# Passage between two phases: first x and W' high parts by GpSimd instead of ScalarE, and another order of the work on four engines

### What does this kernel compute?

```python
def _attn_ref(q, k, v, p):                      # 8 x 8 heads, 576 tokens, 64 wide; p has 32 rows
    ...
    p_packed = sm_attn(p, k, v)                 # softmax(p k^T / 8) v
    out = sm_attn(q, p_packed, p_packed)        # softmax(q packed^T / 8) packed
def _moe_ref(x, w_in, w_out, a, b):             # 4608 x 512, 512 x 2048, 2048 x 512
    h = x @ w_in
    h2 = h * h
    h3 = h2 * h
    P = a[0] + a[1] * h + a[2] * h2 + a[3] * h3
    Q = 1.0 + np.abs(b[0]) * np.abs(h) + np.abs(b[1]) * h2
    g = P / (Q + 1e-06)
    return (g @ w_out).astype(np.float32)
# reference(): _attn_ref, its heads laid side by side, _moe_ref, then _moe2_ref (a second layer)
```

### Which lines change?

The high parts of the first x and of the W' blocks 0, 1 and 2 are copied by GpSimd, between its items of the last two groups, and no longer by ScalarE. On TensorE `features(1)` moves behind `pack(last)` and no longer has a wait of its own ahead of it. On ScalarE the first reciprocal goes ahead of `second_terms(last - 1)` and the first half of job b ahead of both. On VectorE the first numerator and the first g go ahead of the low parts of block 1, which now stand behind `second_sums(last - 1)`; `back(0)` goes ahead of `numerator(1)`. The first `outputs` waits for the last copy out of each pair of PSUM banks where it first writes them, not for both in front. Two buffers of the rational phase change places.

```diff
@@ -510,10 +510,9 @@
         pe.wait_ge(exp1_ready, GROUPS)
         features(pe, 0)
         scores_of_q(pe, last - 1)
-        pe.wait_ge(wp_act_out, 2 * b - 1)
-        features(pe, 1)
         last_block(pe, b, 0)
         pack(pe, last)
+        features(pe, 1)
         turn_packed(pe, last)
         last_block(pe, b, 1)
         last_block(pe, c, 0)
@@ -602,29 +601,25 @@
         a, b, c, d, e, f = range(job_at(last), JOBS)
         second_terms(act, last - 2)
         last_pair_to_sbuf(act, last)
-        early["x_hi"](act, 0)
-        early["block_hi"](act, 0)
         qT_to_sbuf(act, last)
         first_terms(act, last)
         packT_to_sbuf(act, last - 1)
         job_to_sbuf(act, a, 0)
         job_to_sbuf(act, a, 1)
-        early["block_hi"](act, 1)
         early["head"](act, 0)
+        job_to_sbuf(act, b, 0)
+        early["reciprocal"](act, 0)
         second_terms(act, last - 1)
-        job_to_sbuf(act, b, 0)
         packT_to_sbuf(act, last)
         job_to_sbuf(act, b, 1)
         act.wait_ge(probs1T_ready, GROUPS)
         early["head"](act, 1)
         job_to_sbuf(act, c, 0)
-        early["reciprocal"](act, 0)
         early["reciprocal"](act, 1)
         job_to_sbuf(act, c, 1)
         early["head"](act, 2)
         job_to_sbuf(act, d, 0)
         job_to_sbuf(act, d, 1)
-        early["block_hi"](act, 2)
         job_to_sbuf(act, e, 0)
         job_to_sbuf(act, e, 1)
         second_terms(act, last)
@@ -729,16 +724,16 @@
         turn_probs1(dve, last)
         turn_probs2(dve, last - 2)
         scores2_maxima(dve, last - 1)
-        early["block_lo"](dve, 1)
         inverse_sum1(dve, last)
         normalized_pack(dve, last)
+        early["numerator"](dve, 0)
         second_sums(dve, last - 1)
-        early["numerator"](dve, 0)
+        early["high"](dve, 0)
+        early["block_lo"](dve, 1)
         turn_probs2(dve, last - 1)
         scores2_maxima(dve, last)
-        early["high"](dve, 0)
+        early["back"](dve, 0)
         early["numerator"](dve, 1)
-        early["back"](dve, 0)
         early["numerator"](dve, 2)
         early["rest"](dve, 0)
         early["high"](dve, 1)
@@ -754,7 +749,7 @@
         early["high"](dve, 2)
         early["back"](dve, 2)
 
-    def gpsimd(pool, step, den_ready):
+    def gpsimd(pool, early, den_ready):
 
         pool.memset(ident[:, :], 0.0).then_inc(consts, 1)
         pool.wait_ge(consts, 1)
@@ -788,7 +783,7 @@
             pool.wait_ge(w_hi_done, n + 1)
             pool.tensor_tensor(low, w_arrived(n), high.bitcast(F32), ALU.subtract).then_inc(w_lo_done, 1)
 
-        for i in range(GROUPS):
+        for i in range(GROUPS - 1):
             if i >= 2:
                 normalized_probs2(pool, i - 2)
             if i >= 1:
@@ -797,15 +792,21 @@
                 weights_low(pool, n)
             if i >= 1:
                 shifted_scores2(pool, i - 1)
-        step(pool, 0)
-        pool.wait_ge(den_ready, 1)
+        early["x_hi"](pool)
+        early["block_hi"](pool, 0)
+        normalized_probs2(pool, GROUPS - 3)
+        packT_low(pool, GROUPS - 2)
+        early["step"](pool, 0)
+        shifted_scores2(pool, GROUPS - 2)
+        early["block_hi"](pool, 1)
+        normalized_probs2(pool, GROUPS - 2)
         packT_low(pool, GROUPS - 1)
-        normalized_probs2(pool, GROUPS - 2)
-        step(pool, 1)
+        early["step"](pool, 1)
         shifted_scores2(pool, GROUPS - 1)
-        step(pool, 2)
+        early["block_hi"](pool, 2)
+        early["step"](pool, 2)
         normalized_probs2(pool, GROUPS - 1)
-        step(pool, 3)
+        early["step"](pool, 3)
 
     return dict(sync=sync, tensor=tensor, scalar=scalar, vector=vector, gpsimd=gpsimd,
                 a2_stored=a2_stored, wp_stored=wp_stored, wp_act_out=wp_act_out, stores_of=stores_of,
@@ -831,8 +832,8 @@
     vec = lambda name, i, dt=F32: sb(name, [P, 2, CHUNK], vec_at + i * STRIP, dt)
     h_abs = vec("h_abs", 0)
     den = [vec(f"den{i}", at) for i, at in enumerate((1, 7, 2))]
-    rec = [vec(f"rec{i}", at) for i, at in enumerate((4, 3))]
-    num = [vec(f"num{i}", at) for i, at in enumerate((6, 5, 8, 9))]
+    rec = [vec(f"rec{i}", at) for i, at in enumerate((5, 3))]
+    num = [vec(f"num{i}", at) for i, at in enumerate((6, 4, 8, 9))]
     g_hi = [vec(f"g_hi{i}", at, F32R) for i, at in enumerate((10, 11, 13))]
     g_lo = [vec("g_lo0", 12, F32R), sb("g_lo1", [P, 2, CHUNK], x_at[1] + 2 * STRIP, F32R)]
     y_out_at = x_at[1] + 3 * STRIP
@@ -987,6 +988,8 @@
         q, f2 = s // FP, s % FP
         pe.wait_ge(g_lo_ready, s + 1)
         for n in range(KT):
+            if s == 0 and n % 2 == 0:
+                pe.wait_ge(attention["wp_act_out"], 2 * JOBS - 1 + n // 2)
             if f2 == 0 and n % 2 == 0:
                 wait_for(pe, y_out_act, 2 * (q - 1) + n // 2 + 1)
             cols = slice(n * P, (n + 1) * P)
@@ -1006,8 +1009,6 @@
                 next_h(pe)
             if s < LAG:
                 continue
-            if s == LAG:
-                pe.wait_ge(attention["wp_act_out"], 2 * JOBS)
             outputs(pe, s - LAG)
 
     def split_x_hi(act, q):
@@ -1015,13 +1016,18 @@
         wait_for(act, h_done, FP * (q - 1))
         act.activation(x_hi[q % 2][:, :, :], x_raw(q), ACT.Copy).then_inc(x_hi_ready, 1)
 
+    def first_x_hi(pool):
+        pool.wait_ge(x_in[0], 32)
+        pool.tensor_copy(x_hi[0][:, :, :], x_raw(0)).then_inc(x_hi_ready, 1)
+
     def split_block_hi(act, bt, n, k):
         act.wait_ge(block_in[n], 16 * (bt + 1))
         act.activation(wp_hi[n][:, k, :], block_raw(n)[:, k, :], ACT.Copy).then_inc(block_hi_ready, 1)
 
-    def first_block_hi(act, n):
+    def first_block_hi(pool, n):
+        pool.wait_ge(block_in[n], 16)
         for k in range(HEAD_TILES):
-            split_block_hi(act, 0, n, k)
+            pool.tensor_copy(wp_hi[n][:, k, :], block_raw(n)[:, k, :]).then_inc(block_hi_ready, 1)
 
     def magnitudes(act):
         act.wait_ge(coef_in, 96)
@@ -1164,13 +1170,13 @@
             step_vector(dve, s)
             extras_vector(dve, s, slice_lo)
 
-    early_scalar = dict(x_hi=split_x_hi, block_hi=first_block_hi, head=head_scalar, reciprocal=reciprocal_scalar)
+    early_scalar = dict(head=head_scalar, reciprocal=reciprocal_scalar)
     early_vector = dict(x_lo=split_x_lo, block_lo=first_block_lo, numerator=numerator, high=high_part, back=times_back,
                         rest=remainder, low=low_part)
     return dict(sync=sync, tensor=tensor, scalar=scalar, vector=vector, gpsimd=gpsimd,
                 coefficients=coefficients, first_loads=(first_chunk, first_block, second_block, last_blocks),
                 features=features, coefficients_in=coefficients_in, magnitudes=magnitudes, biases=biases,
-                early_scalar=early_scalar, early_vector=early_vector, early_gpsimd=step_gpsimd, den_ready=den_ready, store_y=store_y,
+                early_scalar=early_scalar, early_vector=early_vector, early_gpsimd=dict(step=step_gpsimd, x_hi=first_x_hi, block_hi=first_block_hi), den_ready=den_ready, store_y=store_y,
                 y_to_sbuf_act=y_to_sbuf_act, ring_at=ring_at, vec_at=vec_at,
                 y_out=y_out, stats_at=x_at[0], coef_in=coef_in, x1_at=x_at[1], win2_at=win2_at, h_done=h_done, y_stored=y_stored,
                 y_done=y_done, g_lo_ready=g_lo_ready, slice_lo_ready=slice_lo_ready, y_out_act=y_out_act, num3_ready=num3_ready)
```

### Where does the old version spend its time?

One profiled execution on the slowest core, in us unless ns is written; L12 is line 12 of the kernel. 1 busy time (PEld: TensorE's weight loads), 2 busy tenths in 40 slices (PEclk: granted clock), 3 DMA queues, 4 the chain that ended last, 5 costly groups with the idle time before them and its releaser, 6 DMA issues.

```text
span 1163.7 us, 22820 instructions
## 1 busy us (share of the span) xinstructions
PE 1117.4 (96%) x8480; PEld 999.4 (86%) x8480; DVE 1006.0 (86%) x1634; ACT 877.2 (75%) x1370; POOL 448.3 (39%) x332
## 2 busy tenths in 40 slices
PE   5788889999999999999999999999999999999998
PEld 3455559999999999999999999998788888888887
DVE  6987889999999999999999999998767676776771
ACT  4677898888888888888888888866756666675673
POOL 3755543343343433433434334345524334343200
PEclk9989999999999999999999999999999999999999
DMA  9999963210212122112121121121453635445441
GB/s 340 375 357 405 352 238 104 85 40 29 86 49 76 33 64 86 39 46 69 50 76 50 47 86 40 57 74 57 145 177 127 193 118 180 144 149 170 130 157 46
DMA packets 94544, 149.69 MB, mean 129 GB/s; under 512 B 10992, under 2 KB 58096, under 8 KB 94448
## 3 DMA queue, kind: packets, MB, share of 16 engines
q1 hardware_dynamic: 94448, 148.41, 37.9%
HBM read 91.23 MB, written 57.15 MB: 128 GB/s over the span
## 4 chain that ended last, share of the span: by engine, by line
PE 87%; DVE 5%; ACT 3%; issue 2%; DMA 2%; POOL 0%; SPq 0%; DVEq 0%; ACTq 0%; POOLq 0%
PE ps_y L73 12%; PE ps_y L75 12%; PE ps_y L74 11%; PE ps_h L73 6%; PE ps_h L75 6%; PE ps_h L74 6%; PE ps_o L75 5%; PE ps_o L74 5%; PE ps_o L73 5%; PE ps_h L1562 4%; PE ps_h L1564 4%; PE ps_h L1563 4%; PE ps_turn L395 2%; PE ps_s L412 1%; PE ps_s L467 1%
## 5 line engine op out<-in xcount | busy, mean ns | idle before, releaser
L1088 POOL TENSOR_TENSOR den<-den,h_abs 128x576 f32<-128x576 f32 x128 | 224.2, 1752 | 380.8 <-ACT den L1041 380.8
L73 PE MATMUL ps_y<-g_hi,wout_hi 128*128 128x288 f32 x1024 | 303.2, 296 | 1.6 <-ACT wp_out L579 1.6
L74 PE MATMUL ps_y<-g_lo,wout_hi 128*128 128x288 f32 x1024 | 302.1, 295 | 0.0
L75 PE MATMUL ps_y<-g_hi,wout_lo 128*128 128x288 f32 x1024 | 301.1, 294 | 0.0
L73 PEld LDWEIGHTS ps_y<-g_hi,wout_hi 128*128 128x128 f32 x1024 | 191.8, 187 | 1.9 <-ACT wp_out L579 1.9
L75 PEld LDWEIGHTS ps_y<-g_hi,wout_lo 128*128 128x128 f32 x1024 | 192.9, 188 | 0.0
L74 PEld LDWEIGHTS ps_y<-g_lo,wout_hi 128*128 128x128 f32 x1024 | 192.1, 188 | 0.0
L73 PE MATMUL ps_h<-x_hi,wp_hi 128*128 128x288 f32 x512 | 152.7, 298 | 1.2 <-DVE wp_lo L1103 1.1
L74 PE MATMUL ps_h<-x_lo,wp_hi 128*128 128x288 f32 x512 | 151.4, 296 | 0.0
L75 PE MATMUL ps_h<-x_hi,wp_lo 128*128 128x288 f32 x512 | 150.8, 295 | 0.0
L1035 ACT ACTIVATE h_abs<-ps_h 128x576 f32<-128x576 f32 x128 | 83.3, 651 | 82.8 <-PE ps_h L75 82.6
(11 more groups left out here) (174 smaller groups left out, 2490.0 us busy)
## 6 DMA issues: line engine op xcount, KB each, us to landing
wp_scratch<-wp_out SPq DMA_DIRECT2D x32, 512.0 KB, 6.9
wp_lo<-wp_scratch SPq DMA_DIRECT2D x32, 512.0 KB, 4.2
c_scratch<-terms SPq DMA_DIRECT2D x32, 512.0 KB, 2.8
c_raw<-c_scratch SPq DMA_DIRECT2D x32, 512.0 KB, 4.4
k_main<-in_k SPq DMA_DIRECT2D x16, 576.0 KB, 8.7
q_main<-in_q SPq DMA_DIRECT2D x16, 576.0 KB, 8.2
v_main<-in_v SPq DMA_DIRECT2D x16, 576.0 KB, 7.8
y_scratch<-y_out SPq DMA_DIRECT2D x16, 576.0 KB, 3.3
```

The source lines that it names most:

```text
L73: pe.matmul(out, lh, rh, start=first, stop=False)
L74: pe.matmul(out, lh, rl, start=False, stop=False)
L75: return pe.matmul(out, ll, rh, start=False, stop=last)
L1088: pool.tensor_tensor(den[s % 3][:, :, :], den[s % 3][:, :, :], h_abs[:, :, :], ALU.mult)\
```

### How long did it take before?

| what | value |
|---|---|
| time, median of three | 1162.5 us (1161.58 to 1165.7) |
| the profiled execution's own time | 1165.48 us |
| its span in the profile | 1163.7 us |
| TensorE matmul busy | 1117.4 us, 96% |
| VectorE busy | 1006.0 us, 86% |
| ScalarE busy | 877.2 us, 75% |
| GpSimd busy | 448.3 us, 39% |
| TensorE in 150 to 180 us | 24.26 of 30 us |
| ScalarE in 150 to 180 us | 28.04 of 30 us |
| VectorE in 150 to 180 us | 26.74 of 30 us |
| TensorE in 200 to 220 us | 20.00 of 20 us, VectorE 19.86, ScalarE 17.75 |

### What was expected?

TensorE is full from 185 us, so only that stretch's start counts; before it, ScalarE's and then VectorE's lists decide. Of 2.5 us gained, 0.5 us is kept: 1162.5 - 0.5 = 1162.0 us, range 1159.3 to 1164.8 us.

### Did it help?

New time over old: 1.0031, so close to no change.

| what | before | changed |
|---|---|---|
| time, median of 18 executions each | 1163.49 us | 1167.01 us (1164.94 to 1170.64) |
| ratio to the kernel before, 95% interval | | 1.0031 [1.0021, 1.0041] |
| the profiled execution's own time | 1165.48 us | 1165.89 us |
| its span | 1163.7 us | 1164.0 us |
| ScalarE busy in the span | 877.2 us | 874.7 us |

The changed kernel is slower by 3.5 us. So I compare the traces piece by piece and take the size from the medians.

A forecast was written before the change was run, and what follows sets the result against it.

The forecast's parts named there:

- The query copy was to start some 2.5 us earlier: Query copy in the passage: without a 1.70 us wait and 1.15 us copy, it starts near 139.5 instead of 142.22.
- Features(1) was put near 153: Features(1) on TensorE, now ahead of the last turn of packed, its low parts later on VectorE: near 153 us.
- the last turn of packed behind it near 155.5: Last turn of packed, standing behind features(1): near 155.5 us instead of 153.23.
- The last products of packed and w_in were to begin some 2 us late: Last job products on TensorE: begin some 2 us late; ScalarE, relieved of 1.17 us, makes that up by about 165.
- The outputs were to start up to 1.65 us earlier: First outputs on TensorE: wait for one bank pair less, at most 1.65 us, so start up to that much earlier.
- the wait for VectorE's low parts: Features(6) waits for VectorE's 2.50 us of low parts, ending at about the old time; 0.5 of 2.5 us kept.
- the sum, 1162.5 less 0.5 us: Whole kernel: 1162.5 us less the 0.5 us counted as kept gives 1162.0 us.
- The way to the slower side that was named: Last turn of packed 3 us late, VectorE never makes it up, features(6) about 2 us late: 1164.5 us; no chance given.

### Why was the prediction wrong?

The forecast was 1162.0 us, 0.5 us less than before; the changed kernel took 1167.01 us against 1163.49 us, a ratio of 1.0031 [1.0021, 1.0041].

The main cause is TensorE's granted clock. The new order gathers TensorE's idle time into longer pieces. It stands for 3.92 us in one piece ahead of the first product of job c (the third of the last six products of packed and w_in), and the clock behind that is 0.68 and 0.81 in the stretches from 153 to 160 us, where the kernel before has 1.00. It stands for 1.72 + 1.09 us ahead of the second part of features(6), and the clock behind that is 0.64 and 0.68 from 180 to 190 us, where the kernel before has 1.00 again. In the profiled execution the pieces of the passage behind the two took 1.55 and 2.70 us more than in the same kernel with 43 spare matmuls laid into the two idle times, and every other piece of the passage was the same within 0.01 us.

The spare matmuls leave every list of the other engines as it is. With 18 of them ahead of features(6) alone the kernel took 1166.65 us; with 25 more ahead of job c, on the same chip, 1163.14 us, beside 1162.95 us for the kernel before. So the filling wins the loss back and no more. The ratio to the kernel before was then 0.9981 [0.9953, 1.0008], and with the 25 alone 0.9979 [0.9953, 1.0006]; both intervals lie wholly below that of the changed kernel. The Trainium skill (TensorE: Matmul & The Clock Gate, "Why this matters for your kernels") advises against long idle gaps between bursts of matmuls, since the clock returns to half behind them. The trace agrees: behind the 3.92 us the eight score products took 2.19 us together, where they take 1.19 us with the idle time filled.

- The query copy was to start some 2.5 us earlier, until features(0) meets block 0 of W', which "still lands near 141": right in the gain, 2.7 us, counted from the last turn of queries. From that turn to features(0) it is 3.6 us instead of 6.6. Block 0 did not stay where it was: its high part is copied from 139.09 us on, 1.1 us earlier from the same event than before.
- Features(1) was put near 153, waiting for low parts of block 1, and the last turn of packed behind it near 155.5: wrong. Features(1) still reads block 0 (two steps share a block of W'), had nothing to wait for, and ran at 147.13; the turn came at 148.83, 3.5 us earlier from the same event than before.
- The last products of packed and w_in were to begin some 2 us late: wrong in sign. Job c began 1.0 us earlier, counted from the same event. But it could have come earlier still: GpSimd's new list has normalized probabilities (1.58 us) ahead of the last low part of packed, whose input was ready at 150.4. The forecast had no term for that list. With that pair turned back alone the kernel took 1164.23 us.
- The outputs were to start up to 1.65 us earlier, and most of the gain was to run into the wait for VectorE's low parts, with 0.5 us kept: the outputs started 2.6 us earlier, more than allowed, and the rest was near. VectorE's low parts, and features(6) behind them, came 0.83 us earlier.
- That wait itself was taken as free. In the profiled execution it was followed by a low clock until 188 us, and the 0.83 us won turned into 1.87 us lost. With the old wait of the first outputs put back alone the clock there stayed at 1.00 and the kernel took 1164.19 us. This second loss isn't steady: with the same idle time the clock stayed at 1.00 in two other profiles, and the kernel before with the new wait of the outputs alone measured 0.9993 [0.9968, 1.0019].

The step that failed is thus the sum, 1162.5 less 0.5 us: it let the gain run into a longer wait of TensorE and had no term for what idle time, gathered into one piece, does to the granted clock. That term was put at nothing without a reason, and it measured 1.55 + 2.70 us in the profiled execution. The way to the slower side that was named (a late turn of packed) didn't happen.

What stays open: how the 3.5 us divide between the two idle times. Filling the one ahead of job c was enough for the whole (on another chip), and filling the other alone won nothing; yet the old wait of the outputs won 2.3 us back by the distance of the medians with the 3.85 us ahead of job c, and a clock of 0.75 behind them, still there. The traces show 1.9 of the 3.5 us in the passage. The profile of the kernel before has a low stretch of its own (a clock of 0.54 from 144 to 147 us, behind 2.38 us of idle time) and lies 2 us above its median, so its typical execution may lose less there; one profile for each kernel can't say. Nor is it split how much of what turning the pair on GpSimd back won is the clock's, and the changed kernel wasn't timed beside the experiments.

### What carries over to other kernels?

Before moving waits on a busy TensorE, add up its idle time as single pieces: taking out a short wait ahead of one that can't move makes the second longer, and the clock behind it may fall (here it did in some executions and not in others). A busy share near 100% hides this (5.00 us of 5 held 40 matmuls at full clock and 29 at 0.68); count the matmuls of a stretch, or read its granted clock. To test for it, fill the idle time with spare products into a PSUM bank that is about to be overwritten: if more work takes less time, as the 25 matmuls ahead of job c did by 3.5 us, the clock was the cost. And where a high part moves to GpSimd, look at what comes to stand ahead of its next small item that TensorE waits for.

### What did the runs show of the hardware?

- The same idle time is not always followed by a low clock: 1.7 + 1.1 us ahead of features(6) was followed by 0.64 in the changed kernel's profile, by 0.80 with the pair on GpSimd turned back, and by 1.00 in two others (spare products ahead of job c alone; the kernel before with the new wait of the outputs). The 3.7 to 3.9 us ahead of job c was followed by a low clock in all three profiles that have it, for some 3.5 us in two of them and 10 us in the third (an estimate from the granted clocks of the stretches from 150 to 165 us, the low level counted as 0.5).
- A pair of copies of 128x512 from fp32 to the rounded form takes 1.18 us on GpSimd and 1.15 us on ScalarE, so the two are about equal for such copies.
- Two-input work of GpSimd beside VectorE's was slow on both sides in the changed kernel: the low part of packed took 1.56 us beside VectorE's low parts of block 1 and 0.80 us in the group before it, and those low parts took 2.40 us there and 1.28 us for block 2 with GpSimd at rest. The Trainium skill (GPSIMD Engine Reference, "Key points") says that GpSimd shares its SBUF interfaces with VectorE and that instructions with two SBUF inputs contend; the trace agrees.
